# The second router's logits of a fused attention and two-layer MoE kernel: TensorE products in place of VectorE multiply-and-sum passes

## What was changed

The router weights are loaded as 512 x 8 over the partitions (16 KB), no longer broadcast. TensorE transposes each `y_sb` into bank 6 (`turn_y`), VectorE copies that to `yT` (`yT_out`), TensorE multiplies it with `wg2` into bank 7 (`next_logits`), and VectorE copies the eight columns to `logits` (`logits_out`). The eight passes on VectorE go. `turn_y(j-1)` stands between the transposes of the hidden rows of tile j and up(j+1), `next_logits(j-1)` behind up(j+1).

```diff
--- before.py
+++ after.py
@@ -59,7 +59,7 @@
         self.engine.wait_ge(self.sem, self.offset + self.base + self.k)
 
 
-def attention_moe(nc, q, k, v, w_gates1, moe_w1, moe_w2, w_gate2_t, moe2_w1, moe2_w2, out):
+def attention_moe(nc, q, k, v, w_gates1, moe_w1, moe_w2, w_gate2, moe2_w1, moe2_w2, out):
     ctx = ExitStack()
     with ctx:
         def sb(name, shape, dt=F32):
@@ -159,7 +159,8 @@
         e_cmp = sb_routing("e_cmp", [P, NCOL, E])
         routing.close()
 
-        wg2 = sb("wg2", [P, E, DM])
+        wg2 = sb("wg2", [P, KD, E])
+        yT = sb("yT", [P, DM])
         src_now = sb("src_now", [P, 1], I32)
         dst_now = sb("dst_now", [P, 1], I32)
         x_in = sb("x_in", [P, DM])
@@ -168,7 +169,6 @@
         hid = sb("hid", [P, F])
         hid_hi = sb("hid_hi", [P, KF, P], F32R)
         hid_lo = sb("hid_lo", [P, KF, P], F32R)
-        l_now = sb("l_now", [P, E])
 
         psum = ctx.enter_context(nc.psum_tensor("psum", [P, 8, 512], F32))
         ps_tr, ps_o, ps_x = 4, 6, 7
@@ -188,6 +188,7 @@
         in_layer = [[sem(f"{name}_layer{layer}") for name in (
             "src_ready gathered x_in_tr x_split x_inT_ev h_mm h_ev h_tr hT_hi hT_lo y_mm y_ev y_stored l_step").split()]
             for layer in range(2)]
+        y_turned, yT_done, l2_mm = [sem(n) for n in "y_turned yT_done l2_mm".split()]
         y_stored_0, y_stored_1 = [sems[-2] for sems in in_layer]
         w_in = [sem(f"w_in{i}") for i in range(2)]
 
@@ -555,8 +556,7 @@
 
                     act.wait_ge(listed_ready, 1)
                     act.wait_ge(gathered, 16)
-                    act.dma_start(wg2[:, :, :], w_gate2_t.rearrange("(o e) d -> o e d", o=1).to_broadcast(
-                        [P, E, DM])).then_inc(wg_in, 16)
+                    act.dma_start(wg2[:, :, :], w_gate2.rearrange("(k p) e -> p k e", p=P)).then_inc(wg_in, 16)
 
                 def y_out(j):
 
@@ -564,7 +564,7 @@
                     if not isinstance(j, int):
                         act.wait_ge(y_stored, j * 16)
                         if layer == 0:
-                            act.wait_ge(l_step, j * (E + 1))
+                            act.wait_ge(y_turned, j)
                     elif layer == 1:
                         act.wait_ge(y_stored_0, (rest_before + 3) * 16)
                     a.activation(y_sb[:, :], psum[:, 5, :], ACT.Copy,
@@ -735,7 +735,7 @@
                     dve.wait_ge(l_copy, TOK_TILES + 1)
                 else:
 
-                    dve.wait_ge(in_layer[0][-1], (rest + 3) * (E + 1))
+                    dve.wait_ge(in_layer[0][-1], rest + 4)
                     chain.link(w.tensor_copy(tok1[:, :], listed[:, 0, 0:T]))
                     chain.link(w.tensor_scalar(vd, tok1[:, :], 0.0, None, ALU.is_gt))
                     chain.link(w.tensor_copy(src[:, :], src_i[:, :]))
@@ -866,21 +866,21 @@
                                   for x in (hid_hi, hid_lo)]
                         w.tensor_tensor(lo, psum[:, 2 + half, :], hi.bitcast(F32), ALU.subtract).then_inc(hT_lo, 1)
 
-                def next_logits(j):
+                def yT_out(j):
 
                     if layer == 1:
                         return
-                    dve.wait_ge(y_ev, j + 2)
-                    done = j * (E + 1)
+                    dve.wait_ge(y_turned, j + 1)
                     if not isinstance(j, int):
-                        dve.wait_ge(l_step, done)
-                    for e in range(E):
-                        if e >= 2:
-                            dve.wait_ge(l_step, done + e - 1)
-                        w.tensor_tensor_reduce(psum[:, 6 + e % 2, :], y_sb[:, :], wg2[:, e, :], 1.0, 0.0, ALU.mult,
-                                               ALU.add, l_now[:, e:e + 1]).then_inc(l_step, 1)
-                    dve.wait_ge(l_step, done + E)
-                    w.tensor_copy(logits[:, bass.ds(j, 1), 0:E], l_now[:, :].unsqueeze(1)).then_inc(l_step, 1)
+                        dve.wait_ge(l2_mm, j)
+                    w.tensor_copy(yT[:, :], psum[:, 6, :]).then_inc(yT_done, 1)
+
+                def logits_out(j):
+
+                    if layer == 1:
+                        return
+                    dve.wait_ge(l2_mm, j + 1)
+                    w.tensor_copy(logits[:, bass.ds(j, 1), 0:E], psum[:, 7, 0:E].unsqueeze(1)).then_inc(l_step, 1)
 
                 def hidden_and_weights(j):
 
@@ -910,17 +910,19 @@
                         dve.wait_ge(gathered, (j + 2) * 16)
                         next_rows(j + 2)
                         x_in_out(j + 1)
+                    if not isinstance(j, int):
+                        logits_out(j - 2)
                     hidden_and_weights(j)
-                    next_logits(j - 1)
-
-                if layer == 0:
-                    dve.wait_ge(wg_in, 32)
+                    yT_out(j - 1)
+
                 tile(1)
                 with dve.Fori(2, NTILE - 1) as j:
                     with dve.If(j < rest + 2):
                         tile(j)
                 tile(rest + 2, last=True)
-                next_logits(rest + 2)
+                logits_out(rest + 1)
+                yT_out(rest + 2)
+                logits_out(rest + 2)
                 dve.wait_ge(gathered, (rest + 4) * 16)
                 dve.sem_inc(split_turn, 1)
 
@@ -935,6 +937,8 @@
                 pe.sem_inc(y_mm, 1)
                 pe.sem_inc(y_ev, 1)
             pe.sem_inc(lo_done, PIECES)
+            pe.sem_inc(yT_done, 1)
+            pe.sem_inc(in_layer[0][-1], 1)
             pe.wait_ge(consts, 13)
             pe.wait_ge(wg_in, 16)
 
@@ -1102,7 +1106,9 @@
                 ins.then_inc(listed_ready, 1)
                 pe.wait_ge(meta_ready, 4 * layer + 4)
 
-                (_, gathered, x_in_tr, _, x_inT_ev, h_mm, h_ev, h_tr, _, hT_lo, y_mm, y_ev, _, _) = in_layer[layer]
+                (_, gathered, x_in_tr, _, x_inT_ev, h_mm, h_ev, h_tr, _, hT_lo, y_mm, y_ev, _, l_step) = in_layer[layer]
+                if layer == 0:
+                    pe.wait_ge(wg_in, 32)
                 rest = pe.value_load(n_rest[0:1, layer:layer + 1], min_val=E - 3, max_val=NTILE - 3)
 
                 def slot_of(j):
@@ -1166,6 +1172,25 @@
 
                     in_slot(slot, products)
 
+                def turn_y(j):
+                    if layer == 1:
+                        return
+                    pe.wait_ge(y_ev, j + 2)
+                    pe.wait_ge(yT_done, j + 1)
+                    for i in range(KD):
+                        ins = m.transpose(psum[:, 6, i * P:(i + 1) * P], y_sb[:, i * P:(i + 1) * P], ident[:, :])
+                    ins.then_inc(y_turned, 1)
+
+                def next_logits(j):
+                    if layer == 1:
+                        return
+                    pe.wait_ge(yT_done, j + 2)
+                    pe.wait_ge(l_step, j + 1)
+                    for i in range(KD):
+                        ins = m.matmul(psum[:, 7, 0:E], yT[:, i * P:(i + 1) * P], wg2[:, i, :],
+                                       start=(i == 0), stop=(i == KD - 1))
+                    ins.then_inc(l2_mm, 1)
+
                 def split_before(j):
                     return pe.value_load(n_split[0:1, layer, bass.ds(j, 1)], min_val=1, max_val=2 * E)
 
@@ -1183,10 +1208,16 @@
                         transpose_in(j + 1)
                         down(j - 1, slot, split)
                         transpose_hidden(j)
+                        turn_y(j - 1)
                         up(j + 1, slot_next, split_next)
+                        next_logits(j - 1)
                 down(rest + 1, slot_of(rest + 1), split_before(rest + 1))
                 transpose_hidden(rest + 2)
+                turn_y(rest + 1)
                 down(rest + 2, slot_of(rest + 2), split_before(rest + 2))
+                next_logits(rest + 1)
+                turn_y(rest + 2)
+                next_logits(rest + 2)
 
 
 def kernel(**inputs):
@@ -1199,7 +1230,7 @@
         "q": inputs["q"], "k": inputs["k"], "v": inputs["v"],
         "w_gates1": np.concatenate([inputs["moe_w_gate"], inputs["moe_w_output_gate"]], axis=1),
         "moe_w1": inputs["moe_w1"], "moe_w2": inputs["moe_w2"],
-        "w_gate2_t": inputs["moe2_w_gate"].T,
+        "w_gate2": inputs["moe2_w_gate"],
         "moe2_w1": inputs["moe2_w1"], "moe2_w2": inputs["moe2_w2"],
     }
     arrays, args = {}, []
```

## The computation

```python
def _moe2_ref(x, w_gate, w1, w2):          # layer 1 here; x is the result of layer 0
    logits = x @ w_gate                    # 2304 x 8: the logits that the change is about
    expert_idx = np.argmax(logits, axis=1)
    probs = softmax(logits)
    gate_w = probs[np.arange(N), expert_idx]
    for e in range(8):
        mask = expert_idx == e
        xe = x[mask]
        h = np.maximum(xe @ w1[e], 0.0)    # 512 -> 1024
        ye = h @ w2[e]                     # 1024 -> 512
        out[mask] = gate_w[mask, None] * ye
```

## The kernel as it stood

| | |
|---|---|
| time, median of 3 runs | 1041.96 us (1039.98 to 1044.17) |
| the profiled execution's own time | 1044.47 us |
| its span | 1042.9 us |
| TensorE (PE) busy | 819.5 us (79%) |
| VectorE (DVE) busy | 544.4 us (52%) |
| ScalarE (ACT) busy | 427.6 us (41%) |
| granted TensorE clock, mean | 0.887 |
| expert tiles of layer 0, about | 400 to 704 us |
| routing of layer 1 | from 711 us |

### Its profile

How to read it: one execution, slowest core, us unless ns; L and a number is a source line. 1 busy time by engine, 2 the same in 40 slices (tenths; PEclk the granted TensorE clock), 3 DMA queues, 4 the chain that set the end, 5 groups by cost and what they waited for, 6 DMA issues and landing times.

```text
span 1042.9 us, 15960 instructions
## 1 busy us (share of the span) xinstructions
PE 819.5 (79%) x4241; PEld 660.7 (63%) x4242; DVE 544.4 (52%) x1090; ACT 427.6 (41%) x953; POOL 167.1 (16%) x178
## 2 busy tenths in 40 slices
PE   1447777677777627999999999980599999999994
PEld 1236655556656525877778777760478888888873
DVE  3444335325525285678787887868253355155510
ACT  1235536436535424255154443510053455255520
POOL 1200401401402110111111011001011222122210
PEclk9976779788878657999999999995599999999997
DMA  3523423423435108535362555420061556166110
GB/s 57 98 44 70 95 62 64 101 64 64 102 123 170 39 5 308 162 129 190 124 199 82 179 182 189 147 78 10 20 203 53 186 176 209 43 192 206 40 40 13
DMA packets 98962, 117.74 MB, mean 113 GB/s; under 512 B 60919, under 2 KB 65527, under 8 KB 98808
## 3 DMA queue, kind: packets, MB, share of 16 engines
q1 hardware_dynamic: 88632, 88.02, 29.3%
q0 software_dynamic: 7200, 22.55, 6.8%
q10 hardware_dynamic: 3104, 6.85, 2.0%
HBM read 100.37 MB, written 18.09 MB: 114 GB/s over the span
## 4 chain that ended last, share of the span: by engine, by line
PE 47%; SPq 17%; DVE 10%; issue 9%; DMA 9%; ACT 5%; DVEq 1%; POOL 1%; ACTq 1%; POOLq 0%; PEldq 0%
PE psum L1139 20%; PE psum L1162 18%; SPq L253 13%; SPq L266 4%; DMA v<-in_v 3%; DMA x_rows<-x_out 3%; PE psum L1149 3%; DVE w_lo L721 2%; ACT w_hi L539 2%; DVE psum L880 2%; DMA staged<-in_moe_w 1%; ACT prob L497 1%; PE psum L1124 1%; PE psum L1034 1%; PE psum L1050 1%
## 5 line engine op out<-in xcount | busy, mean ns | idle before, releaser
L721 DVE TENSOR_TENSOR w_lo<-staged,w_hi 128x1024 f32 (+1 forms) x128 | 148.2, 1221 | 20.0 <-ACT w_hi L539 20.0
L1162 PE MATMUL psum<-w_hi,hid_hi 128*128 128x512 f32 x352 | 144.5, 411 | 5.6 <-DVE hid_lo L867 4.2
L1162 PE MATMUL psum<-w_hi,hid_lo 128*128 128x512 f32 x352 | 140.5, 399 | 0.0
L1162 PE MATMUL psum<-w_lo,hid_hi 128*128 128x512 f32 x352 | 140.3, 398 | 0.0
L1139 PE MATMUL psum<-w_hi,x_hi 128*128 128x512 f32 x352 | 116.7, 413 | 17.4 <-DVE x_lo L859 17.4
L539 ACT ACTIVATE w_hi<-staged 128x1024 f32 (+1 forms) x128 | 124.8, 1061 | 0.0
L590 ACT ACTIVATE hid_hi<-psum 128x512 fp32r<-128x512 f32 x88 | 47.8, 595 | 182.0 <-PE psum L1149 182.0
L867 DVE TENSOR_TENSOR hid_lo<-psum,hid_hi 128x512 fp32r<-128x512 f32 x88 | 56.7, 686 | 119.5 <-ACT hid_hi L590 116.5
L880 DVE CUSTOM_DVE_ANT_0 psum<-y_sb,wg 128x512 f32<-128x512 f32 x176 | 115.2, 727 | 3.2 <-ACT y_sb L570 3.2
L1139 PE MATMUL psum<-w_lo,x_hi 128*128 128x512 f32 x352 | 113.0, 403 | 0.0
L1139 PE MATMUL psum<-w_hi,x_lo 128*128 128x512 f32 x352 | 112.3, 400 | 0.0
(11 more groups left out here) (173 smaller groups left out, 1174.5 us busy)
## 6 DMA issues: line engine op xcount, KB each, us to landing
staged<-in_moe_w SPq DMA_DIRECT2D x128, 512.0 KB, 4.2
y_rows<-y_sb POOLq DMA_DIRECT2D x22, 256.0 KB, 3.3
v<-in_v SPq DMA_DIRECT2D x8, 576.0 KB
q_raw<-in_q SPq DMA_DIRECT2D x16, 232.0 KB
k_raw<-in_k SPq DMA_DIRECT2D x16, 232.0 KB
x_rows<-x_out ACTq DMA_DIRECT2D x16, 232.0 KB
v_win<-in_v SPq DMA_DIRECT2D x12, 244.0 KB
wg<-in_w_gate_t ACTq DMA_DIRECT2D x1, 2048.0 KB, 8.1
```

Of the source, the lines that this page charges most:

```text
L721: w.tensor_tensor(w_lo[:, at], staged[:, c * PIECE:(c + 1) * PIECE], w_hi[:, at].bitcast(F32), ALU.subtract).then_inc(lo_done, 1)
L1162: ins = m.matmul(psum[:, 5, :], x[:, i, :], wt[:, o:o + DM], start=(i == 0 and x is hid_hi and wt is w_hi), stop=(i == KF - 1 and x is hid ...
```

## A guess before measuring

TensorE was taken to bound the stretch where the change acts. Added work 24 plus waits 44, less 14 and 2.5, gave about +51 us, rounded down to 1042 + 47 = 1089 us, with 1067 to 1112 in 8 cases of 10.

## Timing with the edit

Run time went up by 9.0%.

The changed kernel takes 1136.37 us (median, 1134.72 to 1139.43) against 1043.07 us: a ratio of 1.0901, 95% interval 1.0864 to 1.0938. It is 93 us slower. Its profiled execution has a span of 1135.0 us against 1042.9.

The account below looks back on a forecast made before the run.

Parts of the forecast that it names:

- only 13 to 15 us of VectorE's work lay on the path: Layer 0: of 109 us of multiply-and-sum work leaving VectorE, only TensorE's waits for x_lo, 13 to 15 us, would be saved.
- 2 to 3 more would go at the layer's end: Layer's end: eight passes from 705.15 to 710.6 replaced by transposes, a copy and products, 2 to 3 us less.
- transposes and products add about 24 us: TensorE, each of 22 tiles: four result transposes some 0.45 us and four small products some 0.7 us, about 24 us.
- TensorE stands still for 2.1 us a tile behind hid_hi, 44 us: ScalarE makes two hid_hi copies before y_sb, so TensorE waits about 2.1 us in each of 21 tiles: 44 us.
- in tiles that split weights the products may wait for VectorE, a few us in all: In weight-splitting tiles, TensorE's small products may wait for VectorE's second half of the split: a few us in all.
- The small term for the clock: With short stalls the granted clock, 0.98 and 0.99 before, may fall a little and lengthen the time; no size given.
- The rounding from +51 to +47: The sum of about +51 us was rounded down to 1042 + 47 for idle time already standing elsewhere in the tile.

## Looking back

### Why the prediction was wrong: right way, half the size

The forecast was 1089 us, +47, with a range up to 1112 us; measured was 1136 us, +93. The direction and two mechanisms held; what was left out was as large as what was in.

**Main cause.** TensorE is the engine that sets the length of layer 0 (94 us busy of 100 before), VectorE was not, and the change moves work to TensorE and makes it wait for two other engines in the middle of its list. A tile of the loop takes 18.11 us where it took 13.57. By removing causes one at a time, its parts are:

| part of a tile's period, mean of 19 | us | how it was measured |
|---|---|---|
| kernel before, passes left out | 12.80 | the eight multiply-and-sum passes taken out of VectorE |
| added transposes and products, 0.4 us of wait left | +1.25 | 14.05 with y_sb and yT written earlier and the products moved off the loop's end |
| products at the loop's end | +0.86 | 14.91 with the products put back there |
| wait for y_sb behind hid_hi | +1.62 | 16.53 with ScalarE's order put back too |
| late yT: wait, pause of 2.7 us, low clock | +1.58 | 18.11 with VectorE's order put back too, the changed kernel |

Against that stand 0.77 us a tile that VectorE's passes had cost TensorE (13.57 to 12.80). Over the 19 periods these are +24, +16, +31 and +30 us against -15: 86 of the 92 us of span. The last two parts depend on the order in which they are taken: with the late yT in place, the wait for y_sb is worth 1.20 us (18.11 to 16.91), and with that wait gone the late yT is worth 2.00 (16.91 to 14.91).

**The forecast that only 13 to 15 us of VectorE's work lay on the path, and that 2 to 3 more would go at the layer's end.** The first held: with the passes left out of the kernel before, the loop took 14.6 us less, and TensorE's waits for x_lo before, 13.2 us, had shown it. The end did not gain. The chain from the last y_sb to the logits is shorter (2.9 us for 5.6), but the stretch from the last input's transposes to layer 1's routing grew from 38.1 to 42.5 us, with waits for y_sb and two down-projections partly at the lower clock. With the passes left out and nothing in their place it took 31.3 us, so all that could be won is 21.4 us.

**The forecast that transposes and products add about 24 us.** Near: its own terms, 0.45 and 0.7 us in 22 tiles, give 25, and from start to next start the trace has 0.45 and 0.81 us, 28 us. The net 1.25 us of the table is near it by chance in part: it also holds 0.38 us of wait that is left, and 0.35 us by which the other groups were shorter than in the kernel before, for a reason that is not shown.

**The forecast that TensorE stands still for 2.1 us a tile behind hid_hi, 44 us.** Right in mechanism and nearly in size: 1.75 us of idle time a tile, 37.0 us in the trace, and 2.00 us a tile by the starts. Writing y_sb ahead of the two hid_hi copies took the idle time to 1.3 us and the kernel from 1136 to 1110 us. It came from ScalarE's order; the round trip itself costs 0.4 us a tile.

**The forecast that in tiles that split weights the products may wait for VectorE, a few us in all.** This is the step that failed, in size. The wait itself was a few us (2.6 in the trace, 1.8 of them in the loop), but behind each late product TensorE paused for 2.70 us or a little more, and the next down-projection took 7.2 to 8.1 us in place of 5.8, at a granted clock of 0.50 to 0.64 over its first 3.3 to 4.6 us. With the yT copy moved ahead of the second weight split, and nothing else, the kernel took 1097.24 us, 39 us less, 30 of them in the loop. The prediction took the price of a late operand to be its lateness; it was more than ten times that.

The pause is counted from VectorE's copy and not from the products: from the end of the copy to the next input's transposes it is 3.82 to 3.84 us in all 14 such tiles, seven in the changed kernel and seven in the one with y_sb written earlier. That holds where the products waited up to 1.4 us, and also in the tile where the copy ended 1.24 us before TensorE came to them, with a pause of only 1.63 us. It looks as if TensorE's sequencer, the part that reads its list, is held at the wait and takes up the loop's end only when the copy is done; what within the loop's end takes the 3.8 us was not tried.

**Put at nothing: the place of the products.** At the end of the loop's body they cost a pause of 0.5 us in every tile, and 2.7 us where yT came late. Moved between the input's transposes and the down-projection they cost no pause in any of 19 tiles; the kernel took 1081.63 us (the long pauses went with it, although in seven tiles the copy of yT ended only 0.05 to 0.15 us before the products), and with y_sb and yT written earlier and the router weights waited for later, 1045.8 us, against 1067.1 us with the same three and the products at the loop's end. With 24 matmuls ahead of the loop's end such pauses were 1.2 us in all of the loop before the change, and there were none with the products moved. So the pause goes with the place; that it is the branch and the loads of the next tile's slot and counts, met with nothing queued, is the reading of it, as none of them was taken out. The Trainium skill, "Perfetto Trace Analysis", Sequencer Loop, says that a sequencer pushes engine instructions into a queue and executes control instructions itself. By that rule the branch and loads are free only while queued matmuls last, and the traces agree.

**Also put at nothing: the wait for the router weights ahead of the first tile.** The 16 KB are requested when the first rows are there, at 395.66 us, and TensorE's first transposes start at 401.15 us, 5.5 us later; in the three other executions with this wait they started 2.9 to 5.1 us behind the request. With the wait placed ahead of the loop they start with the rows, at 394.61 us.

**The small term for the clock.** Named as a possible lengthening, it was real (mean granted clock 0.95 over the loop against 0.99). With yT written earlier the 1.75 us waits stood in every tile, and the clock over the loop was 1.00; so it hung mainly on the late yT. It also fell once behind a wait of 1.75 us in the changed kernel, and what decides that is not shown.

**The rounding from +51 to +47,** for idle time that already stood in the tile, had no ground in the trace: the idle time of the loop before was 13 us, about what the waits for x_lo came to, and these were already in the sum.

With y_sb and yT written earlier, the products moved and the router weights waited for later, the kernel takes 1045.8 us, a ratio of 1.0025 to the kernel before. The exchange of VectorE passes for TensorE products is at best even here, because the work it adds to the bounding engine (1.25 us net a tile, 24 us in the loop) is as large as what it takes off the path (21 us).

### What to carry to other kernels

Price moved work on both sides: what it frees is only what the bounding engine waited for (21 of 109 us here), what it adds on the bounding engine counts in full. For each new wait in the bounding engine's list, look up in the order of the engine it waits for what is served first, and put the producer ahead of work that has slack. Let the last thing in a loop's body be long queued work, not a wait followed by short instructions: here that order cost 0.5 us a tile, and 2.7 us and some of the clock where the operand was late.

### What the runs showed of the hardware that was not expected

- A tile loop's end (branch, four register loads, the next waits) costs TensorE next to nothing behind 24 queued matmuls (1.2 us in sum over the loop before the change), 0.5 us behind four small products that were ready, and 2.70 us behind the same products when they had waited for an operand. The latter is 3.82 to 3.84 us from the end of the copy that makes the operand, in all 14 tiles, whatever the products' own wait.
- After each 2.7 us pause of the changed kernel the granted clock fell (0.50 to 0.64 over the next 3.3 to 4.6 us), and in the two kernels with such pauses the next down-projection took 6.7 to 8.2 us. With yT written earlier it stayed at 1.00 over the loop, with 1.75 us waits in all 19 tiles; in the changed kernel it fell once behind such a wait (0.64 over 3.3 us) and once behind a pause of 1.63 us (0.65 over 4.4 us).
- Four fp32 products of 128x128 weights with 8 columns take TensorE 0.81 to 0.95 us, almost twice four transposes of 128 columns (0.41 to 0.5 us): in the trace the four products are eight records, each with a weight load of 0.19 us, where the four transposes are four with 0.14.
